# Summary rows doubled in front of tile 1's bands, and pT's second half copied by ScalarE in tiles 1 to 3

### What is the reference?

```python
# attention: q, k, v are (2, 8, 768, 64); block 32, window 16
k_sum = k.reshape(B, H, nb, block, D).max(axis=3)
v_sum = v.reshape(B, H, nb, block, D).mean(axis=3)
scores_l = scale * q @ k.T           # only |i - j| < 16 is seen
scores_s = scale * q @ k_sum.T + log(block)
a = softmax(concat([masked scores_l, scores_s]))
x = a @ concat([v, v_sum])           # then (2, 768, 512)
# experts: 8 of them, 512 -> 1024 -> 512
logits = x @ w_gate; gate = sigmoid(x @ w_local)
e = argmax(logits) if first token or gate < 0.5 else the previous token's e
x = softmax(logits)[e] * (relu(x @ w1[e]) @ w2[e])
# mixing
theta = x @ w_theta
y = w_tok_r @ (x * cos(theta)) + w_tok_i @ (x * sin(theta))
u = x + y; out = u + relu(u @ w_ch)
```

### Which lines change?

GpSimd builds key window 2, tile 0's value bands and key window 3, then doubles the summary rows, and only then copies tile 1's value bands. The wait in front of the doubling is now for tile 0's bands and the fourth key window. In tiles 1 to 3 ScalarE copies both halves of pT, one after the other; VectorE copies the second half from tile 4 on (before, from tile 1 on).

```diff
+        SUMMARY_TILES = 3
@@ GpSimd, second_rows(b)
                 pool.wait_ge(rows_next if b else rows_first, 1)
-                pool.wait_ge(v_set, TPB * b + 2 - b)
+                pool.wait_ge(v_set, TPB * b + 1)
+                if b == 0:
+                    pool.wait_ge(kw_set, 4)
                 pool.tensor_copy(v_sb[s][WK:NK, 1, :], v_sb[s][WK:NK, 0, :]).then_inc(rows_both, 1)
@@ GpSimd
-            for g in range(2):
-                key_window(g + 2)
-                value_window(g)
+            key_window(2)
+            value_window(0)
+            key_window(3)
             second_rows(0)
+            value_window(1)
             for n in range(1, VB):
                 move_rows(0, n)
@@ ScalarE, tile(g, s)
                 if g != NT - 2:
                     pT_copy(g)
+                if g <= SUMMARY_TILES:
+                    pT_copy(g, 1)
                 if g == TPB - 2:
                     summary_rows()
@@ VectorE, tile(g, s)
                 if g == NT - 2:
                     pT_copy(g, 0)
-                if g:
+                if g > SUMMARY_TILES:
                     pT_copy(g, 1)
```

### What does the profiler show before the change?

The page is one execution under the profiler, slowest core; times in us unless marked ns, Lnnn a source line. Parts: engine busy times, 40 slices in busy tenths (PEclk is TensorE's granted clock), DMA queues, the critical chain, the costliest instruction groups (busy, mean ns, idle before and its releaser), DMA issues.

```text
span 436.3 us, 8186 instructions
## 1 busy us (share of the span) xinstructions
PE 407.2 (93%) x2791; PEld 329.5 (76%) x2792; DVE 254.1 (58%) x403; ACT 193.9 (44%) x428; POOL 81.2 (19%) x128
## 2 busy tenths in 40 slices
PE   7778998199999989999999999999999999999997
PEld 3566876158888868887788778888888888888885
DVE  4798895777373712654314587666678465645352
ACT  1776995604265624653325765334333333123010
POOL 3676785121001211101130002500000000000000
PEclk9999999589999999999999999999999999999999
DMA  8999612920864421517231006500000000000012
GB/s 299 412 408 409 270 50 99 379 103 26 325 230 168 163 101 48 214 51 282 104 79 41 25 2 216 146 0 2 0 0 2 24 24 2 24 26 26 24 50 96
DMA packets 12541, 53.96 MB, mean 124 GB/s; under 512 B 1504, under 2 KB 1632, under 8 KB 10848
## 3 DMA queue, kind: packets, MB, share of 16 engines
q1 hardware_dynamic: 7680, 40.46, 24.1%
q0 software_dynamic: 2960, 9.70, 6.9%
q10 hardware_dynamic: 1872, 3.41, 2.0%
HBM read 40.46 MB, written 13.11 MB: 123 GB/s over the span
## 4 chain that ended last, share of the span: by engine, by line
PE 72%; DMA 6%; DVE 4%; issue 2%; POOL 1%; ACT 1%; ACTq 0%; POOLq 0%; DVEq 0%
PE ps L1330 14%; PE ps L1332 13%; PE ps L1331 13%; PE ps L1477 8%; PE ps L1479 8%; PE ps L1478 8%; DMA xin<-xd,slot_now 5%; PE ps L1414 2%; PE ps L1378 2%; PE ps L1325 1%; DMA xin<-xd,slot_list 1%; PE ps L1228 1%; POOL slot_now L563 1%; DVE r_ol L961 1%; ACT w_h L678 0%
## 5 line engine op out<-in xcount | busy, mean ns | idle before, releaser
L1477 PE MATMUL ps<-z_h,mix_h 128*128 128x512 f32 x144 | 56.9, 395 | 0.0
L1479 PE MATMUL ps<-z_h,mix_l 128*128 128x512 f32 x144 | 56.1, 390 | 0.0
L1478 PE MATMUL ps<-z_l,mix_h 128*128 128x512 f32 x144 | 56.1, 390 | 0.0
L1330 PE MATMUL ps<-w_h,hT_h 128*128 128x512 f32 x104 | 42.0, 403 | 1.2 <-DVE w_l L994 0.7
L994 DVE TENSOR_TENSOR w_l<-w_raw,w_h (+1 forms) x32 | 37.3, 1220 | 9.1 <-ACT w_h L678 8.2
L620 ACT ACTIVATE p<-s,nmax 128x120 f32<-128x120 f32 x96 | 36.5, 384 | 11.8 <-DVE nmax L834 11.7
L1332 PE MATMUL ps<-w_l,hT_h 128*128 128x512 f32 x104 | 40.7, 391 | 0.0
L1331 PE MATMUL ps<-w_h,hT_l 128*128 128x512 f32 x104 | 40.5, 390 | 0.0
L1330 PE MATMUL ps<-w_h,xT_h 128*128 128x512 f32 x96 | 38.4, 400 | 0.0
L1332 PE MATMUL ps<-w_l,xT_h 128*128 128x512 f32 x96 | 37.4, 390 | 0.0
L1331 PE MATMUL ps<-w_h,xT_l 128*128 128x512 f32 x96 | 37.4, 390 | 0.0
(11 more groups left out here) (224 smaller groups left out, 864.9 us busy)
## 6 DMA issues: line engine op xcount, KB each, us to landing
w_raw<-w SPq DMA_DIRECT2D x8, 2048.0 KB, 9.8
mix_raw<-mix SPq DMA_DIRECT2D x1, 4608.0 KB, 14.1
ys<-zero SPq DMA_DIRECT2D x1, 3328.0 KB, 36.4
kfull<-k_full SPq DMA_DIRECT2D x8, 400.0 KB, 8.9
vpad<-v_pad SPq DMA_DIRECT2D x4, 768.0 KB, 12.2
xd<-x_sb POOLq DMA_DIRECT2D x12, 256.0 KB, 3.3
ys<-y_sb ACTq DMA_DIRECT2D x12, 256.0 KB
out<-o SPq DMA_DIRECT2D x12, 256.0 KB, 2.0
```

The costliest lines, as they stand in the source:

```text
L1330: pe.matmul(ps[:, bank, :], a_h[:, k, :], w_h[:, n, :], start=(k == 0), stop=False)
L1477: pe.matmul(ps[:, i, :], w_h, zh, start=(jb == 0 and m == 0), stop=False)
L1478: pe.matmul(ps[:, i, :], w_h, zl, start=False, stop=False)
L1479: mm = pe.matmul(ps[:, i, :], w_l, zh, start=False, stop=(jb == TPB - 1 and m == 1))
```

### How fast was the old version?

| what | value |
|---|---|
| median of 3 runs | 436.29 us (436.17 to 438.89) |
| profiled execution's own time | 438.15 us |
| its span in the profile | 436.3 us, mean granted clock 0.984 |
| PE busy | 407.2 us (93%) |
| DVE busy | 254.1 us (58%) |
| ACT busy | 193.9 us (44%) |
| POOL busy | 81.2 us (19%) |

### What did the forecast say?

No engine's busy time was taken as the bound, but a loop of weighing, transposes and pT copies, with the first weighing late by itself. 1.5 + 0.5 and a little for VectorE made 2.1 us: 434.2 us, range 432.5 to 436.3.

### Faster or slower?

The edit hardly moved the run time (-0.38%).

Over 22 runs each, the changed kernel takes 435.0 us (median) and the kernel before 436.4 us. The ratio is 0.9962, with a 95% interval of 0.9945 to 0.9978. The kernel is about 1.7 us (0.38%) faster, and its median lies inside the stated range of 432.5 to 436.3 us. The ratio is taken over fast runs alone, without the changed kernel's two slow ones of 438.5 and 438.6 us, so it isn't the quotient of the two medians, which are 1.4 us apart.

What follows compares the result with a forecast made beforehand.

Steps and rivals of the forecast that it cites:

- Tile 0: First weighing: with the summary rows doubled before tile 1's bands, it starts near 18.4 instead of 20.01, about 1.5 us earlier.
- Tile 1: Weighing of tile 1: two pT copies on ScalarE release it earlier, as in the next tile, winning 0.4 us.
- Tile 2: Weighing released at 31.07 by VectorE's pT copy; two ScalarE copies of 0.60 would end at 30.28, winning 0.5 us.
- Tile 3: VectorE's pT copy is early in this tile, so moving it to ScalarE costs about 0.4 us.
- The sum: Whole kernel: 1.5 us from the order plus 0.5 from the copies, with a little for VectorE, 2.1 us faster.
- the gain isn't taken back: GpSimd's tile 1 bands and row moves still end about 23.2; tile 1's weighing needs only the first move, near 21.0.
- Does it last: After the early tiles: GpSimd's later bands, full from 49.56, move with the gain; routing and experts follow in a chain.
- Slower by the load on ScalarE: Attention loop: ScalarE becomes the limit, exponentials delayed 0.60 three times, 1.8 us, giving 438.1 us; over 1% slower: chance 0.03.

### Why was the prediction right?

**The main cause.** The forecast was 2.1 us faster, measured was about 1.7 (the interval of the ratio reaches from 1.0 to 2.4 us). The kernel is faster (ratio 0.9962, 0.9945 to 0.9978, about 1.7 us) because tile 0's weighing no longer waits for GpSimd to double the summary rows behind tile 1's bands, and because the copies of pT moved off VectorE let the next tiles keep that gain and add to it. In one trace of each kernel the weighing of tile 0 starts 1.47 us earlier, counted from VectorE's first scores operation. Tile 1 is 1.73 us earlier, tile 2 2.37 us, tile 3 2.16 us, and the first expert tile's transposes 2.26 us (1.87 us by the plain clock of the span, since the keys landed 0.4 us later in that execution).

**Tile 0: forecast 1.5 us, measured 1.47.** The prediction said that the doubling would end near 17.8 us and that pT would then be the last thing waited for. With GpSimd doubling the rows in front of tile 1's bands, it ended at 17.93, and TensorE's remaining idle time of 0.50 us ends with ScalarE's copy. GpSimd's later work was not delayed: its three moves of the rows end at 23.24 us against 23.22.

**Tile 1: forecast 0.4 us, measured 0.26.** The step from tile 0's to tile 1's weighing went from 5.10 to 4.84 us. The forecast took the tile to be released by the copies of pT alone. In the changed kernel the chain runs through VectorE's scores and maxima of tile 2 and ScalarE's exponentials, which don't start earlier just because tile 0's weighing did.

**Tile 2: forecast 0.5 us, measured 0.64.** The step went from 5.96 to 5.32 us. The second copy on ScalarE adds only about 0.5 us behind the first (1.08 us for two, 0.60 for one), where the forecast put 0.60, and VectorE is rid of 0.68 us. The profile of the kernel before names a copy of GpSimd's bands (L512, ended 30.84) as what released this weighing, the prediction VectorE's copy of pT (ended 30.81). The prediction was right: that copy is tile 3's, and in the kernel with only the order on GpSimd changed the weighing of tile 2 started at 30.53 with the same copy ending at 30.77.

**Tile 3: forecast 0.4 us given back, measured 0.11 in the kernel, 0.26 once laid bare.** With tile 3's copy put back on VectorE the weighing moved by 0.11 us only. In four of five traces TensorE stops for 1.1 to 1.8 us inside this tile's eight router matmuls, and both copies are done by the end of that stop. With the loads of the first expert's weights held back until tile 3 was normalized, there was no stop, and the step from tile 2 to tile 3 took 5.40 us with VectorE's copy and 5.66 us with ScalarE's. The sign was right; the size was too large, since two copies were taken as 1.20 us and took 1.08, and a wait that the prediction left out hides it.

**The sum.** The prediction added the two parts as if they were independent: 1.5 for the order and 0.5 for the copies. The total came out near what was measured, the addition didn't, and in part the total was luck: tile 1 fell short by 0.14 us, tile 2 was better by 0.14, and the 0.4 us of tile 3 were hardly paid. With only the order on GpSimd changed (VectorE still copying pT's second half), tile 2's weighing was only 0.79 us earlier, since VectorE, in its fixed order, reached its copy of pT no more than that earlier. With only the copies moved to ScalarE (the rows doubled behind tile 1's bands as before) the steps to tiles 1 and 2 were 0.57 and 0.64 us shorter, 1.21 us together. With the order's 0.79 that is 2.00 us at tile 2, and both together gave 2.37. (The copies alone were 1.52 us earlier at tile 2; 0.31 of it stood already at tile 0, where the copies change nothing, and is left out here.) Of the 1.48 us that the order alone wins at tile 0, VectorE takes 0.69 back in tile 1 unless it is relieved at the same time. The prediction had looked only at GpSimd when it said that the gain isn't taken back.

**Does it last.** It does. GpSimd's full chain of later bands starts 1.77 us earlier, the last router matmuls 1.82 us, and the first expert transposes 1.87 us. The forecast that the gain goes on through the rest of attention and the routing held. In this pair of traces it was lost later, in the expert stage, to a drop of TensorE's clock of 1.6 us in the changed kernel's execution.

**Slower by the load on ScalarE.** The feared case, in which exponentials delayed by 0.6 us in each of three tiles swallow the gain, did not come: ScalarE's idle time ahead of its copy in tile 2 shrank from 1.52 to 0.72 us and was not used up.

**What stays open.** The medians don't prove the split. On one chip the order alone took 1.0004 (0.9967 to 1.0042) of the time before, the copies alone 0.9982 (0.9944 to 1.002), and the changed kernel with tile 3's copy on VectorE 0.9952 (0.9914 to 0.999). They stand in the order that the traces give at tile 2, but the intervals of the two parts contain no change. The split rests on the steps between weighings in single traces, for tiles 0 to 2, where no stop and no drop of the clock disturbed these four. Why TensorE stops in tile 3 is inferred, not shown. From tile 3 on a single trace isn't good enough: with the order alone TensorE did not stop there, and that execution reached the expert stage as early as the changed kernel.

### What carries over to other kernels?

When a wait at the head of a pipeline is removed, look for the engine that has no idle time between that wait and the next tile: here VectorE would have taken back 0.69 of 1.48 us, and moving one 0.68 us copy to an engine that idled 1.52 us kept the gain. Two parts of a change that meet in the same loop don't add; judge them by the step from tile to tile. And before a gain of 0.4% is read from one pair of profiles, look at every stop and every drop of the clock in both: here a stop took 1.1 to 1.8 us and a drop in the expert stage 1.6, as much as the gain of 1.7.

### What did the runs show of the hardware?

**A stop for the next block of instructions.** In four of five traces with the weights loading, TensorE stopped in front of the same matmul for 1.12, 1.33, 1.78 and 1.23 us, with nothing in the profile that it waited for. The instruction queue (q8, 18 packets and 0.29 MB in the whole execution before, so 16 KB each) moved one packet in each trace near that point. With the weights loading it moved 3.3 us after tile 2's weighing in the kernel before (at 34.3 us), 3.6 us after it in the changed kernel (32.7 us), and the stops ended 2.4 to 2.6 us behind the packet. With the order alone it moved after 0.7 us (31.2 us) and there was no stop. With the weights held back it moved 1.4 us (kernel before) and 1.0 us (changed) after tile 2's weighing, and there was none either. These are the instruction queue's lines in the windows 34 to 35 us (kernel before), 32 to 33 us (changed) and 31 to 32 us (order alone), with packets, MB and share of 16 engines:

```profile
q8 instruction: 1, 0.02, 6.3%
```

```profile
q8 instruction: 1, 0.02, 6.2%
```

```profile
q8 instruction: 1, 0.02, 6.3%
```

With the loads held back, the two later stops of each kernel (1.10 and 0.89 us) ended 2.2 to 2.4 us behind a packet of the same queue, while the loads ran at some 400 GB/s; the unheld kernels, whose loads were over by 52 us, have no such stop between 50 and 76 us. So the stops go with the DMA load. It isn't the load alone, as the order alone shows, and what makes a packet come late is not shown; that this queue is TensorE's own is inferred from the times. The Trainium skill, Runtime: NRT & Kernel Launch, section Instruction fetch mechanics, says that a sequencer fetches its instructions in blocks of 16 KiB over a DMA queue of its own and that the cost of crossing a block boundary is mostly hidden. The packet's size here agrees; at this boundary the cost was hidden only in the three traces in which the packet came early.

**The clock in the expert stage.** In both profiled executions TensorE idled (1.48 us before, 1.47 changed) for a gather in front of one expert tile's transposes. Windows around it (us, busy times, granted clock, DMA share, GB/s), first the kernel before, then the changed kernel:

```profile
155.00:160.00 5.00, 3.24 (x16) 2.25 (x15) 0.69 (x1) 2.25 (x4) 1.16 (x2) 1.00 0.07 28
160.00:165.00 5.00, 5.00 (x27) 4.21 (x26) 1.29 (x2) 1.12 (x3) 0.00 (x0) 1.00 0.19 52
```

```profile
155.00:160.00 5.00, 4.48 (x14) 3.44 (x15) 1.99 (x3) 1.75 (x3) 1.15 (x2) 0.66 0.18 54
160.00:165.00 5.00, 5.00 (x28) 4.21 (x27) 0.00 (x0) 0.60 (x1) 0.00 (x0) 1.00 0.00 0
```

The clock stayed at full speed (2.4 GHz) in one and fell to half (1.2 GHz) in the other. GpSimd's gathers on either side, which follow TensorE's tiles, are 12.79 us apart before and 14.40 us apart in the changed kernel:

```profile
159.02 0.98 POOL L566 DMA_INDIRECT xin<-xd,slot_now  x1 [0.79 <-POOL slot_now L563]
...
171.81 0.97 POOL L566 DMA_INDIRECT xin<-xd,slot_now  x1 [0.79 <-POOL slot_now L563]
```

```profile
157.09 0.97 POOL L570 DMA_INDIRECT xin<-xd,slot_now  x1 [0.79 <-POOL slot_now L567]
...
171.49 0.97 POOL L570 DMA_INDIRECT xin<-xd,slot_now  x1 [0.79 <-POOL slot_now L567]
```

The drop cost 1.6 us, and this is where nearly all of the 1.87 us went in that pair of profiles. It comes in some executions and not in others: with the order alone TensorE idled 1.26 us at this place and the clock stayed at 1.00. Among the changed kernel's runs, those with a mean granted clock of 0.983 or 0.984 have a median of 433.3 us (6 runs), those with 0.979 or 0.980 435.3 us (13 runs), the other three (0.972 to 0.975) 438.5. That fits such drops, but the clock isn't all: in another series, nine runs of the kernel before, all at 0.984, took 435.8 to 438.9 us. Whether the change makes the drop more or less frequent was not tested. The Trainium skill, TensorE: Matmul & The Clock Gate, Part 1, lists two states of the clock gate, half rate at 1.2 GHz and full rate at 2.4 GHz. The rows agree: a one-microsecond window inside a drop shows 0.50, one outside shows 1.00, and only windows in which the clock changes lie between (0.62 above).
